# Token mix moved from VectorE to ScalarE and GpSimd, with new search tails and a new order of loads, in a fused top-32 attention, channel mix and expert kernel

### What does this kernel compute?

```python
# q, k, v: (4, 8, 576, 64) float32
scores = (q @ k.T) / 8
kth = 32nd largest of each row; keep scores >= kth, softmax, @ v   # attention
x = attention output as (4, 576, 512)
x_prev = x moved on by one token, zero row in front
xk = mu_k * x + (1 - mu_k) * x_prev                                # token mix
xr = mu_r * x + (1 - mu_r) * x_prev
k = relu(xk @ w_k);  v = k*k @ w_v;  r = sigmoid(xr @ w_r)         # channel mix
x = r * v
# then: each token goes to one of 8 experts, picked by argmax and a
# sequential "keep the previous expert" gate; out = p * (relu(x @ w1[e]) @ w2[e])
```

### Which lines change?

The token mix is written as two scaled copies and their sum: ScalarE makes `MT = mu*x` and `(1-mu)*x_prev` (`terms`, eight activations of 192 columns for a group of heads), GpSimd adds them (`mixed`, two operations of 384 columns), one or two slots later. The factor 1-mu (`om`) is computed once. VectorE's small operations of two SBUF tensors in `bounds` and `reciprocals` become reductions and operations with a scalar; the larger and the smaller maxima now stand in one tile `TOP`. `larger(s+1)` and the three `reciprocals` are issued later in the slot. The items of channel mix go k, k, k, k, g, r, g, r, l, v, v, not with both r before both g. TensorE and ScalarE handle a pair's q transposes behind the scores. In the loads, 128 columns of constants come first, and VectorE's first search no longer waits for mu and the gate weights.

```diff
-ITEMS = [("k", 0), ("k", 1), ("k", 2), ("k", 3), ("r", 0), ("r", 1), ("g", 0), ("g", 1), ("l", 0), ("v", 0), ("v", 1)]
+ITEMS = [("k", 0), ("k", 1), ("k", 2), ("k", 3), ("g", 0), ("r", 0), ("g", 1), ("r", 1), ("l", 0), ("v", 0), ("v", 1)]
...
+            sp.dma_start(C[:, 0:128], consts[:, 0:128]).then_inc(consts_in, 16)
             load_kq(0)
-            sp.dma_start(C[:, 0:FIRST_CONSTS], consts[:, 0:FIRST_CONSTS]).then_inc(consts_in, 16)
             load_kq(1)
+            sp.dma_start(C[:, 128:FIRST_CONSTS], consts[:, 128:FIRST_CONSTS]).then_inc(late_consts_in, 16)
             load_kq(2)
...
# GpSimd
-                wait(pool, rd_done, g + 1)
+                wait(pool, rd_done, 2 * g + 2)
...
-            def differences(g):
+            def mixed(g, w):
...
-                nc.gpsimd.tensor_tensor(DX[:, c:c + 2, :], XT[:, c:c + 2, o + 1:o + QW + 1], XT[:, c:c + 2, o:o + QW],
-                                        ALU.subtract).then_inc(dx_done, 1)
+                wait(pool, mt_done, 2 * g + w + 1)
+                if u > 0:
+                    wait(pool, item_done, NITEM[u - 1, "kr"[w], 3 if w == 0 else 1] + 1)
+                nc.gpsimd.tensor_tensor(XM[:, w, c:c + 2, :], MT[:, w, 0, :, :], MT[:, w, 1, :, :], ALU.add).then_inc(xm_done, 1)
...
# ScalarE
+            def terms(g, w):
...
+                wait(act, xm_done, 2 * (g - 1) + w + 1)
+                wait(act, tr_out, PT_ITEM["x", 6 + 3 * g] + 1)
+                for j in range(2):
+                    c = 2 * pp + j
+                    nc.scalar.activation(MT[:, w, 0, j, :], XT[:, c, o + 1:o + QW + 1], ACT.Copy, scale=mu[:, w, c:c + 1])
+                    last = nc.scalar.activation(MT[:, w, 1, j, :], XT[:, c, o:o + QW], ACT.Copy, scale=om[:, w, c:c + 1])
+                last.then_inc(mt_done, 1)
...
                 if step_at(k - 1):
                     relu(k - 1, 0)
                     relu(k - 1, 1)
+                if x_group(k) is not None:
...
+                    terms(2 * u + pp, 0)
                 for i in ends(k, 1):
                     item_copy(i)
...
                     exps(k - 1, 1)
+                if x_group(k) is not None:
+                    u, pp = x_group(k)
+                    terms(2 * u + pp, 1)
...
# VectorE, bounds
-                    nc.vector.tensor_tensor(MN[:, :, :], TOP[:, m, :, TOPK - 1:TOPK - 18:-1], LOW[:, m, :, :], ALU.min).then_inc(top_chain, 1)
+                    pairs = TOP[:, m, :, :].rearrange("p t (w x) -> p t x w", w=2)[:, :, 0:17, :]
+                    nc.vector.tensor_reduce(MN[:, :, :], pairs, AX.X, ALU.min).then_inc(top_chain, 1)
...
-                    nc.vector.tensor_tensor(NB[:, s % 4, :, :], TOP[:, m, :, 0:TOPK + 2:TOPK + 1],
-                                            const("signs").unsqueeze(1).to_broadcast([128, 2, 2]), ALU.mult).then_inc(bounds_done, 1)
+                    nc.vector.tensor_scalar(NB[:, s % 4, :, 0], TOP[:, m, :, TOPK - 1], -1.0, None, ALU.mult).then_inc(bounds_done, 1)
+                    wait(dve, top_chain, topped(s) + (5 if steady else 2))
+                    nc.vector.tensor_scalar(NB[:, s % 4, :, 1], KTH[:, m, :], HUGE, None, ALU.mult).then_inc(bounds_done, 1)
...
# VectorE, reciprocals and the mix
-                    nc.vector.tensor_tensor(RM[:, m, :, :], const("half").unsqueeze(1).to_broadcast([128, 2, 2]),
-                                            RD[:, m, 4:6].unsqueeze(2).to_broadcast([128, 2, 2]), ALU.mult).then_inc(rd_done, 1)
-
-            def mixed(g):
...
-                for w in range(2):
-                    for c in (2 * pp, 2 * pp + 1):
-                        nc.vector.scalar_tensor_tensor(XM[:, w, c, :], DX[:, c, :], mu[:, w, c:c + 1], XT[:, c, o:o + QW],
-                                                       ALU.mult, ALU.add).then_inc(xm_done, 1)
+                    for j in range(2):
+                        nc.vector.tensor_scalar(RM[:, m, j, :], const("half"), RD[:, m, 4 + j:5 + j], None, ALU.mult).then_inc(rd_done, 1)
...
# VectorE, search(s, k): larger(s + 1) stood before the first smaller maxima, and now
# stands behind the first replacements; reciprocals(g, 0..2) stood between the maxima
# of round 1, and now stand in rounds 1 and 2 of the loop at the end
...
-                        dve.wait_ge(consts_in, 16)
                         dve.wait_ge(zero_row_set, 1)
-                        dve.wait_ge(small_in, 4 * 16)
                         larger(0)
                     search(k, k)
+                    if k == 4:
+                        dve.wait_ge(late_consts_in, 32)
+                        dve.wait_ge(small_in, 4 * 16)
+                        nc.vector.tensor_scalar(om[:, :, :], mu[:, :, :], -1.0, 1.0, ALU.mult, ALU.add).then_inc(om_set, 1)
...
# TensorE (ScalarE's copies alike)
                 for p in kq_pairs(k):
                     kq_transposes(p, "k")
-                    kq_transposes(p, "q")
+                    if k < 2:
+                        kq_transposes(p, "q")
                 if step_at(k + 2):
                     scores(k + 2)
+                for p in kq_pairs(k):
+                    if k >= 2:
+                        kq_transposes(p, "q")
...
-                        wait(pe, xm_done, 8 * (u + 1))
+                        wait(pe, xm_done, 4 * u + 3)
+                    elif (kind, at) == ("r", 0):
+                        wait(pe, xm_done, 4 * u + 4)
```

More of the change, by code:

```diff
@@ L77, in x_group, with mixes @@
     return divmod(n // 3, 2) if n >= 0 and n % 3 == 0 and n // 3 < 2 * NU else None
+def mixes(k):
+    n = k - 8
+    if n < 0 or n // 6 >= NU or n % 6 > 1:
+        return []
+    return [(2 * (n // 6) + n % 6, w) for w in range(2)]
 def pt_items():
@@ L211, in build @@
         mu = sb("mu", [128, 2, DC])
+        om = sb("om", [128, 2, DC])
         wg = sb("wg", [128, DC, E + 1])
@@ L240, in build @@
         wr = WMIX[:, DC * FF + FC * DM:].rearrange("p (c d) -> p c d", c=DC)
-        TOP = sb("TOP", [128, 2, 2, TOPK + 2])
-        LOW = sb("LOW", [128, 2, 2, 17])
+        TOP = sb("TOP", [128, 2, 2, 64])
+        KTH = sb("KTH", [128, 2, 2])
         MN = sb("MN", [128, 2, 17])
@@ L253, in build @@
         XT = sb("XT", [128, DC, S + 1])
-        DX = sb("DX", [128, DC, QW])
+        MT = sb("MT", [128, 2, 2, 2, QW])
         XM = sb("XM", [128, 2, DC, QW])
@@ L317, in build @@
         den_done, rc_done, rd_done, norm_done = sem("den_done"), sem("rc_done"), sem("rd_done"), sem("norm_done")
-        dx_done, xm_done = sem("dx_done"), sem("xm_done")
+        om_set, mt_done, xm_done = sem("om_set"), sem("mt_done"), sem("xm_done")
         item_done, item_out, sig_done = sem("item_done"), sem("item_out"), sem("sig_done")
@@ L520, in _ @@
                 extras(k, [(k, 1)])
+                for g, w in mixes(k):
+                    mixed(g, w)
                 if x_group(k + 1) is not None:
@@ L570, in relu @@
             def relu(s, i):
-                wait(act, bounds_done, s + 1)
+                wait(act, bounds_done, 2 * s + 2)
                 if s >= 2:
@@ L609, in x_copy @@
                 wait(act, tr_done, PT_ITEM["x", k] + 1)
-                wait(act, xm_done, 4 * (2 * u + pp - 2 * QB + 3))
+                wait(act, mt_done, 2 * (2 * u + pp - 2 * QB + 3))
                 four = PTR[:, 0, :].rearrange("p (n x) -> p n x", x=128)
@@ L615, in x_copy @@
                 nc.scalar.activation(XT[64:128, c:c + 2, o + 128:o + QW], four[64:128, 2:4, 64:128], ACT.Copy).then_inc(tr_out, 1)
+            def terms(g, w):
+                u, pp = divmod(g, 2)
+                o = u % QB * QW
+                wait(act, xm_done, 2 * (g - 1) + w + 1)
[5 more added lines that the diff above has]
+                last.then_inc(mt_done, 1)
             def item_copy(i):
@@ L650, in _ @@
                     kq_copy(p, "k")
-                    kq_copy(p, "q")
+                    if k < 2:
+                        kq_copy(p, "q")
                 if step_at(k + 2):
                     scores_copy(k + 2)
+                for p in kq_pairs(k):
+                    if k >= 2:
+                        kq_copy(p, "q")
                 if step_at(k - 1):
@@ L656, in _ @@
                     relu(k - 1, 1)
+                if x_group(k) is not None:
+                    if k == 6:
+                        act.wait_ge(om_set, 1)
+                    u, pp = x_group(k)
+                    terms(2 * u + pp, 0)
                 for i in ends(k, 1):
@@ L759, in reciprocals, with found @@
                     wait(dve, rc_done, g + 1)
-                    nc.vector.tensor_tensor(RM[:, m, :, :], const("half").unsqueeze(1).to_broadcast([128, 2, 2]),
-                                            RD[:, m, 4:6].unsqueeze(2).to_broadcast([128, 2, 2]), ALU.mult).then_inc(rd_done, 1)
-            def mixed(g):
[L765 to L769, removed]
-                for w in range(2):
-                    for c in (2 * pp, 2 * pp + 1):
```

(33 more changed lines are left out.)

17 lines of the change are left out of this document (3 added, 14 removed).

### What does the profiler show before the change?

One profiled execution on the slowest core, in us unless ns is written; L12 is line 12 of the kernel. 1 busy time (PEld: TensorE's weight loads), 2 busy tenths in 40 slices (PEclk: granted clock), 3 DMA queues, 4 the chain that ended last, 5 costly groups with the idle time before them and its releaser, 6 DMA issues.

```text
span 1292.0 us, 22779 instructions
## 1 busy us (share of the span) xinstructions
PE 1114.6 (86%) x7902; PEld 813.3 (63%) x7903; DVE 814.8 (63%) x2590; ACT 581.5 (45%) x937; POOL 580.1 (45%) x535
## 2 busy tenths in 40 slices
PE   5166879898989899898989898998589999999996
PEld 3144667777777777786777777888444444444443
DVE  0899979999989899989989899910601000000100
ACT  3255656657665757665666666532011111111110
POOL 0565647666566767574757575721021111111111
PEclk9576989898999989897989898999689999999998
DMA  5700000020100020100000000046014441440110
GB/s 121 225 2 19 20 1 12 21 57 13 38 2 14 20 69 1 32 20 14 20 13 2 13 2 13 2 167 257 6 57 157 159 156 39 165 160 32 35 37 4
DMA packets 82257, 70.89 MB, mean 55 GB/s; under 512 B 62504, under 2 KB 62504, under 8 KB 82155
## 3 DMA queue, kind: packets, MB, share of 16 engines
q1 hardware_dynamic: 78098, 58.26, 14.4%
q0 software_dynamic: 4000, 11.28, 2.6%
q10 hardware_dynamic: 56, 0.02, 0.0%
HBM read 60.08 MB, written 11.27 MB: 55 GB/s over the span
## 4 chain that ended last, share of the span: by engine, by line
PE 65%; DVE 14%; ACT 9%; issue 8%; SPq 2%; POOL 1%; DMA 1%; ACTq 0%; POOLq 0%; DVEq 0%
PE PM L1114 15%; PE PS L1215 12%; PE PM L1231 10%; PE PS L1078 7%; PE PTR L1060 5%; ACT BIG L575 4%; DVE BIG L787 4%; DVE TOP L780 3%; PE PS L1051 3%; PE PS L1043 3%; ACT BIG L588 2%; DVE XM L772 2%; PE PS L1231 2%; DVE LOW L780 2%; PE PM L1119 2%
## 5 line engine op out<-in xcount | busy, mean ns | idle before, releaser
L456 POOL TENSOR_TENSOR BIG<-BIG 128x576 f32<-128x576 f32 x144 | 204.6, 1442 | 176.3 <-ACT BIG L575 176.3
L780 DVE MAX8 TOP<-BIG 128x8 f32<-128x288 f32 x576 | 230.1, 443 | 0.0
L1114 PE MATMUL PM<-XM,WMIX 128*128 128x192 f32 x1152 | 219.7, 334 | 4.0 <-DVE XM L772 3.9
L1114 PEld LDWEIGHTS PM<-XM,WMIX 128*128 128x128 f32 x1152 | 184.5, 191 | 20.0 <-issue 15.5
L787 DVE MATCH_REPLACE8 BIG<-TOP,BIG 128x288 f32<-128x288 f32 x432 | 186.9, 438 | 0.0
L992 DVE TENSOR_SCALAR WMIX<-PS 128x512 f32<-128x512 f32 x22 | 15.2, 691 | 270.7 <-PE PS L1215 270.7
L1060 PE MATMUL PTR<-C,BIG 128*128 128x128 f32 x720 | 119.3, 302 | 60.0 <-ACT BIG L588 38.5
L1215 PE MATMUL PS<-BIG,WMIX 128*128 x352 | 160.6, 599 | 5.5 <-ACT WMIX L688 4.7
L449 POOL TENSOR_TENSOR BIG<-BIG 128x576 int32<-128x576 int32 x72 | 101.1, 1404 | 131.8 <-DVE BIG L795 91.7
L1114 PE MATMUL PM<-KSQ,WMIX 128*128 128x192 f32 x768 | 159.3, 355 | 0.0
L1060 PEld LDWEIGHTS PTR<-C,BIG 128*128 128x128 f32 x720 | 91.5, 156 | 80.9 <-ACT BIG L588 57.6
(11 more groups left out here) (138 smaller groups left out, 1398.2 us busy)
## 6 DMA issues: line engine op xcount, KB each, us to landing
BIG<-in_moe_w SPq DMA_DIRECT2D x16, 2048.0 KB, 13.2
x_rows<-XROW SPq DMA_DIRECT2D x24, 192.0 KB, 2.4
BIG<-in_k SPq DMA_DIRECT2D x32, 128.0 KB, 2.3
BIG<-in_q SPq DMA_DIRECT2D x32, 128.0 KB, 2.4
BIG<-in_v SPq DMA_DIRECT2D x32, 128.0 KB, 2.4
WMIX<-in_moe_w_k SPq DMA_DIRECT2D x1, 2048.0 KB, 8.2
WMIX<-in_moe_w_v SPq DMA_DIRECT2D x1, 2048.0 KB, 15.4
WMIX<-in_moe_w_r SPq DMA_DIRECT2D x1, 1024.0 KB, 10.3
```

The costliest lines, as they stand in the source:

```text
L456: nc.gpsimd.tensor_tensor(pt, SC[:, (2 * s + i) % 8, :], pt, ALU.subtract).then_inc(sub_done, 1)
L780: nc.vector.max(out_, HL[:, m, which, i, :]).then_inc(top_chain, 1)
L1114: last = nc.tensor.matmul(bank[:, e * QW:(e + 1) * QW], w[:, c, f * 128:(f + 1) * 128], x, start=(c == 0), stop=(c == chunks - 1))
```

### What were the times without the change?

| | before |
|---|---|
| median of three runs | 1290.55 us |
| profiled execution, its time | 1293.83 us |
| its span | 1292.0 us |
| TensorE busy | 1114.6 us (86%), 7902 matmuls |
| VectorE busy | 814.8 us (63%) |
| ScalarE busy | 581.5 us (45%) |
| GpSimd busy | 580.1 us (45%) |
| mean granted TensorE clock | 0.92 of full |
| HBM read / written | 60.08 / 11.27 MB |

### What was predicted before the run?

VectorE set the pace, then TensorE would bind at 10.0 us a step; 50 us from 62 steps, 15 from the first ten and 19 from the start sum to 84 us, so about 1206 us, 1168 to 1242 in 8 of 10 cases.

### Faster or slower?

Change in run time: +1.3%.

The changed kernel takes 1308.8 us (median of four runs, 1307.91 to 1310.27), against 1291.8 us for the kernel before on the same chip (the median of four runs, the three of the table above and one more): a ratio of 1.0134, 95% interval 1.0112 to 1.0155. The kernel became 1.3% slower. The profiled execution has a span of 1306.9 us, 14.9 us more than before. The forecast was 1206 us.

What follows compares the result with a forecast made beforehand.

Steps and rivals of the forecast that it cites:

- The start: VectorE's first search, at 35.54 us behind the gate weights, would start near 16 us: 19 us, all on the path.
- The first ten steps: Steps without channel mix, before the 62 with it, follow VectorE and give 1.5 us each, 15 us.
- ScalarE gains eight short activations in three steps, about 0.8 us a step on 7.2, and still has room: ScalarE's part of the token mix: about 0.8 us a step added on 7.2, with room left.
- from 10.4 to about 9.0 us a step: VectorE's busy time: 1.8 us of work a step taken, 0.4 us put back, and its waits shrink too.
- should cost about what the small reduction does, 167 ns or less: Replacements of VectorE's small operations of two SBUF inputs, 598 and 382 ns before: 167 ns or less.
- Then TensorE binds, at 10.0 us a step: With VectorE relieved, TensorE sets the pace; some waits stay, steps of 10.2 to 10.3 us, about 50 us over 62 steps.
- the later reciprocals only as a risk: If later reciprocals and new ScalarE work stall TensorE in its order, little more than the start is left, 1240 us.
- Behind 900 us nothing changes: The part of the kernel after 900 us was to give no gain and no loss.
- The way to a slower time that the forecast named: ScalarE's terms and GpSimd's sums stretch the loop mask, exponential, transpose by 0.5 us a step: 36 us, about 1308 us.
- a chance of 0.03: Chance given to a slower kernel, beside 0.95 for faster by over 0.3% and 0.02 for within 0.3%.

### Why was the prediction wrong?

The forecast was 1206 us, the kernel took 1308.8 us. The main cause is where ScalarE's work stands in its queue, at two places. The new order of the channel mix items moved the sigmoid (0.84 us, with a table load of 1.28 us in front and another behind it) from the head of ScalarE's slot to a place between the relus and the copy of the transposed weights, for which TensorE waits. And the eight scaled copies stand behind the relus and behind the exponentials. With the sigmoid alone moved to the slot's end the changed kernel took 1263.9 us, 45 us less. With the copies alone moved in front of the scores' copy (and GpSimd's sums of a unit's second group spread over two slots) it took 1261.0 us, 48 us less. With both it took 1216.4 us, 92 us less, and the forecast had missed by 103 us. How the 48 us divide between the copies and GpSimd's sums was not tried; copies that nobody reads gained 16.5 us by the same move, on a kernel with the old order of items and the mix on VectorE (1281.8 to 1265.3 us).

The measured kernels also lead step by step from the kernel before to the changed one. Each value holds at its place in this row of kernels:

| kernel | us | difference |
|---|---|---|
| before | 1291.8 | |
| plus the early start | 1278.4 | -13.4 (16 against the kernel before on the same chip) |
| plus the small operations and the rest of the order of loads | 1270.4 | -8.0 |
| plus the new places of reciprocals, larger halves and q transposes | 1247.3 | -23.1 |
| plus the scaled copies on ScalarE, read by nobody | 1281.8 | +34.5 |
| the copies and GpSimd's sums in place of VectorE's mix | 1274.5 | -7.3 |
| plus the new order of items: the changed kernel | 1308.8 | +34.3 |

Point by point:

- The start, 19 us for a first search that no longer waits for the gate weights: right. Alone it gave 16 us.
- The first ten steps, which carry no channel mix, were to give 1.5 us each, 15 us. They gave nothing: the first and the tenth search start 78.2 us apart before (35.5 and 113.7 us) and 82.9 us after (15.4 and 98.3 us), and 83.2 us with the early start as the only change.
- The order of items got no term at all. That is the first step that failed: the forecast did not ask in which place of the slot each item ends, and what ScalarE does in that place. It costs 34 us net on the changed kernel (1274.5 us with the old order), of which the sigmoid's place is 45 us and the rest a gain: with the sigmoid and the copies in better places, the new order gives 21 us (1237.5 to 1216.4 us). The price of the sigmoid's place is not a constant. With the new order and the mix back on VectorE it was 7 us (1287.4 to 1280.1), and the kernel before with the new order of items as its only change took 1327.6 us, 36 us more, where VectorE's wait for the gate items (`r`) grew as well (8.6 to 23.4 us between 200 and 400 us).
- "ScalarE gains eight short activations in three steps, about 0.8 us a step on 7.2, and still has room": the second step that failed, and of the same weight. The copies took 443 ns each, 8 x 0.443 / 3 = 1.18 us a step. Eight copies a group that nobody reads, at the same places in ScalarE's queue, took a kernel with the old items and the mix on VectorE from 1247.3 to 1281.8 us. Their busy time is 24 x 8 x 0.443 = 85 us, of which 34.5 reached the end, while ScalarE had some 65 us in 200 free. Free time in an engine's sum says nothing of the moment: in each third slot these copies stand in front of copies and exponentials for which other engines are about to wait.
- VectorE was to fall "from 10.4 to about 9.0 us a step". It fell to 9.8 us, and to 10.0 us in the 1216.4 us kernel (193.7 x 10.30 / 200). Between 200 and 400 us the mix had taken 0.6 us a step, not the 0.8 us of the average. The small operations cost 1.1 us a step in the 1216.4 us kernel where they cost 1.2 us before, and the `larger` operation of two tensor inputs rose from 1125 to 1388 ns.
- The replacements of the small operations "should cost about what the small reduction does, 167 ns or less", 0.4 us a step in all: mis-sized. Bounds, merge and masks together took 74.9 us from 100 to 900 us before (39.5, 25.2 and 10.2) and 86.9 us after (29.2, 16.1, 13.1 and 28.5). Only the merge, a reduction, got clearly cheaper (382 to 204 ns).
- "Then TensorE binds, at 10.0 us a step", and steps take 10.2 to 10.3 us: it did not come to that. The steps took 11.41 us, with TensorE busy for 171.8 and VectorE for 172.1 of 200 us, and TensorE waited 82.5 us for one copy of ScalarE's (31.3 us before). The forecast took the busiest engine for the bound, where the waits point to a loop through VectorE, ScalarE, GpSimd and TensorE in the order of their queues: neither of the two was over 86% busy. With the same work in better places the steps took (746.9 - 15.3) / 71 = 10.30 us. That this is the forecast's figure is partly luck: there VectorE is the fuller engine, at 10.0 us busy a step, and TensorE takes 185.2 x 10.30 / 200 = 9.5 us, at a granted clock of 1.00 in place of 0.94.
- The new places of the reciprocals, the larger halves and the q transposes had no term either, and the forecast saw the later reciprocals only as a risk. Together they gave 23 us (1270.4 to 1247.3).
- "Behind 900 us nothing changes": right for routing and experts (0.9 us more), but the end of the channel mix between the last search and routing took 9.3 us longer.
- The way to a slower time that the forecast named (ScalarE's terms in front of the exponentials and GpSimd's sums in front of the next halves, 0.5 us a step, 1308 us) has half of what happened as its mechanism: it names the copies and sums whose places cost 48 us. That its price met the measured time is luck. It left out the sigmoid's 45 us, and it counted no gain but that of the start, where the new places gave 23 us and the small operations 8 us. The steps grew by 0.35 us, and a chance of 0.03 was far too small for a change that puts work into a queue in the middle of a loop.

### What carries over to other kernels?

Where several engines run in-order queues around one loop, an engine's free share is no room: look for what the next engine waits for, and put extra work behind it, or beside a wait that the engine has anyway. Here the same work in other places of the queues made 1216 us out of 1309. Price such a place on the kernel at hand: the same sigmoid cost 45, 7 or about 3 us, by what else the loop was waiting for. And a plan that deals work out to places by cost moves everything behind the edit: list in which place each costly operation ends, before and after.

### What did the runs show of the hardware?

A VectorE operation with a scalar and one tensor input of 128x2 can take many times its usual time beside a GpSimd operation. VectorE and GpSimd in the changed kernel, in order of time:

```profile
277.21 2.78 POOL L466 TENSOR_TENSOR BIG<-BIG 128x576 f32<-128x576 f32 x2 [1.13 <-ACT BIG L583]
277.32 2.70 DVE L796 TENSOR_SCALAR RM<-C,RD 128x2 f32<-128x2 f32 x2
...
279.93 1.17 DVE L808 MAX8 TOP<-BIG 128x8 f32<-128x288 f32 x3
...
280.67 0.76 POOL L497 TENSOR_TENSOR ONM<-OS,RM 128x128 f32<-128x128 f32 x2
281.02 0.20 DVE L773 TENSOR_REDUCE MN<-TOP 128x34 f32<-128x68 f32 x1
```

Two masks of 128x2 took 2.70 us beside two GpSimd operations of 2.78 us, and 0.34 us at 243.23 us, where GpSimd ran nothing; a reduction at 281.02 us, in the middle of GpSimd's two operations, took its usual 0.20 us. The first of a step's two bounds took between 148 and 1172 ns (200 to 500 us), as the operation of two tensors in its place had taken between 145 and 1191 ns before. The Trainium skill states this under "SBUF — State Buffer", section "Who interferes with whom": the pair of ports that VectorE shares with GpSimd is an exclusive lock, which operations with a scalar can take in a two-port mode while reductions cannot. The trace agrees with both: the two masks were held up for as long as GpSimd's two operations ran, and the reduction was not. It does not show the ports themselves.

The load of ScalarE's table in front of the sigmoid took 1283 ns in all its 11 cases, and the sigmoid started right behind it (303.59 + 1.28, then 304.88). The Trainium skill gives the same figure for the load under "ScalarE: Activation LUTs", section "What ACT_TABLE_LOAD costs". What the two loads and the sigmoid cost the kernel depended on where they stood and on the rest of the loop: moved to the slot's end from the head of the slot they gave 3 us, within the noise (1247.3 to 1244.5); from behind the relus 45 us (1308.8 to 1263.9), but 7 us where the mix stood on VectorE (1287.4 to 1280.1).
